# A ring of six units for the attention output x, its stores moved in SP's order, and two weight splits moved

## The chip, the cores and the metric

One core of one Trainium2 chip. The metric is device time in microseconds (us) of one execution. The kernel before takes 757.91 us (median of 3 runs, 756.81 to 760.41). The profiled execution took 758.03 us, of which the profile's span covers 756.2 us.

## The reference

Inputs q, k and v hold 2 batches of 8 heads with 768 tokens of 64 numbers. Three stages follow each other:

- attention per head: six hash bits per query and key (the signs of a product with proj); a score counts only where the two hashes agree; softmax over the scores, then the product with v;
- a first feed-forward: h = max(x w1, x w2, x w3) with 768 columns, then x = h w_out;
- a second one: h = x w_in with 2048 columns, ELU, then the product with the second w_out, 1536 x 512 results.

## The kernel before, in words

All products keep near-fp32 precision: each operand is split into a high part (rounded to fp32r, made by ACT) and a low part (the rest, made by POOL or DVE by a subtraction), and three matmuls make one product.

**Attention.** Sixteen heads go through a software pipeline of slots, written out by hand for each engine and numbered from -3 to 18 (line 99). Slot s has 12 steps. In it PE makes the scores of head s (lines 686 and 687), the row maxima of head s+1 (line 672; a reduction on DVE takes them, line 543), the value products of heads s-1 and s (lines 701 to 703). ACT takes each score block's exponential twice (lines 407 and 408), POOL makes the low half p_lo (line 340).

Heads are prepared in pairs. In an odd slot PE transposes q and k of the next pair (line 644). ACT and DVE split them (lines 370 and 480), and in the even slot that follows PE projects them to hashes (lines 656 to 658), DVE makes the bits from these (lines 491 and 494), and SP spreads everything over the operand buffers by DMA:

- line 285: high parts, two DMAs of 384 KB in the program's count; line 242: four more with low parts (`operands_2`). SP issues none of them before the scores of the head before are done and the low halves are made (`st_ready` and `lo_done`, lines 276 to 280);
- line 298: four DMAs with the bits, after `bits_done`. The first two are what the row maxima at the start of the next slot wait for (line 666).

**The output x.** A unit is half the tokens of a pair of heads, 128 x 384 numbers, and there are 16 units. ACT copies the value product of a head into x and its denominators into inv (`outcome`, lines 353 to 362). DVE divides unit s-2 at the end of slot s (`divide`, line 593, the last DVE instruction of a slot but for the last slots). In slot s+1 ACT and POOL split the unit (lines 446 and 346), and SP stores it to DRAM (`keep_x`, line 222), from where the feed-forward reads it once more. x is a ring of four units.

**SP's order in a slot** (`emit`, lines 253 to 300), strictly one after the other:

1. for slots 3 to 16, the store of unit s-3, which waits for DVE's division at the end of slot s-1;
2. the load of v for head s+1 (waits for v's low part and sum, lines 259 and 260);
3. in slot 12, six loads of w1 to w3; in even slots 0 to 10, four loads of q and k for the pair transposed in the next slot (line 233);
4. in even slots up to 12, the DMAs of lines 285, 242 and 298.

The last two units are stored in the feed-forward's part of SP's program (line 1235), before it waits for all stores (line 1238) and loads x again.

**Second feed-forward, the end of each batch** (p = 0 and 1). w_in's tiles are worked on in 8 groups; a batch's products with w_out are 30 steps, and step r needs the r-th row block of w_out split: ACT's `out_high(r)` (line 1422), then POOL's `out_low(r)` (line 1318), then PE (lines 1900 to 1902). In a group ACT makes `below` (line 1427), `exponent` (line 1432) and `g_high` (line 1437) for four tiles, and `out_high` for two steps. After the last group ACT splits steps 16 and 17 (line 1546), which PE takes next (line 1945).

Of the kernel before, what the change touches and what calls it, by code (L numbers as in the profile page):

```python
# [39 lines left out]
P = 128  # L40
# [15 lines left out]
RING = 3  # L56
FIRST_SLOT, LAST_SLOT = -3, HEADS + 2
KEPT = 8
LAG = T
EPS = 1e-9  # L60
EPS_HI = 2.0 ** -30
# [43 lines left out]
def wait(eng, sem, count):  # L105

    if count > 0:
        eng.wait_ge(sem, count)


def attention(nc, sems, q, k, v, proj, w1, w2, w3, xh, xl, raw, wh, wl, banks, w_loaded, w_split, w_ready, f_ready,
              o_read, xl_done, kept_x, x_kept):
    ctx = ExitStack()
    with ctx:
        def sb(name, shape, dt=FP32):
            return ctx.enter_context(nc.sbuf_tensor(name, shape, dt))
# [46 lines left out]
        p_lo = sb("p_lo", [P, KEPT, HALF], FP32R)  # L163
        half_max = sb("half_max", [P, 2, T, 2])
        row_max = sb("row_max", [P, 2, P])
        x = sb("x", [P, 4, HALF])
        inv = sb("inv", [P, 4, HALF])

        st_ps = [banks[:, i, :] for i in range(RING)]
# [52 lines left out]
        def keep_x(sp, unit):  # L222

            sp.wait_ge(x_done, unit + 1)
            sp.dma_start(kept_x[:, unit * HALF:(unit + 1) * HALF], x[:, unit % 4, :]).then_inc(x_kept, 16)

        def sync(sp):
            def load_qk(pair, par, index, heads=(0, 1)):

                wait(sp, t_ready, index)  # L230
                for dst, src, loaded in ((q_raw, q_v, q_in[par]), (k_raw, k_v, k_in[par])):
                    for a in heads:
                        sp.dma_start(dst[:, par, :, a, :], src[bass.ds(pair * 2 + a, 1), :, :, :].rearrange(
                            "h p t d -> p (h t) d")).then_inc(loaded, 16)

            def operands_2(heads, first):

                for a in range(first, 2):
                    slot = heads[a]
                    for dst, src in ((operands[slot][0:D, 2:4, :], parts[a * D:(a + 1) * D, 2:4, :]),  # L240
                                     (operands[slot][D:P, 2:4, :], parts[a * D:(a + 1) * D, 0:2, :])):
                        sp.dma_start(dst.bitcast(FP32), src.bitcast(FP32)).then_inc(spread2[a], 16)  # L242

            load_qk(0, 0, 0, heads=(0,))
            sp.wait_ge(consts, 1)
            for quad in range(2):
                dst = proj_raw[quad // 2 * D:(quad // 2 + 1) * D, quad % 2, QUAD * quad:QUAD * quad + 2 * BITS]
                sp.dma_start(dst.rearrange("p (a n) -> p a n", a=2),
                             proj.unsqueeze(1).to_broadcast([D, 2, BITS])).then_inc(proj_in, 16)
            sp.wait_ge(k_in[0], 32)  # L250
            load_qk(1, 1, 0)

            def emit(s):
                if 0 <= s.off - 3 < HEADS - 2:
                    keep_x(sp, s.count(1, -3))
                if s.has_max:

                    head = s.count(1, 1)
                    wait(sp, vl_done, s.count(1))
                    wait(sp, vsum_done, s.count(1))  # L260
                    sp.dma_start(v_raw[:, (s.off + 1) % 2, :, :],
                                 v_v[bass.ds(head, 1), :, :, :].rearrange("h p t d -> p (h t) d")
                                 ).then_inc(v_in[(s.off + 1) % 2], 16)
                if s.off == HEADS - 4:
                    for m in range(2):
                        for j, w in enumerate((w1, w2, w3)):
                            sp.dma_start(raw[:, m, j * DM:(j + 1) * DM].rearrange("p (t n) -> p t n", n=P),
                                         w[:, m * P:(m + 1) * P].rearrange("(t p) n -> p t n", p=P)
                                         ).then_inc(w_loaded[m], 16)
                if not s.odd and 0 <= s.off < HEADS - 4:  # L270

                    load_qk(s.count(0.5, 2), s.off // 2 % 2, s.count(1, 2))
                if s.has_hash:

                    split = s.count(1, 4)
                    wait(sp, st_ready, s.count(STEPS) if s.off >= 2 else 0)
                    if s.off == FIRST_SLOT + 1:
                        sp.wait_ge(hi_done, 2)
                    else:
                        sp.wait_ge(lo_done, split)  # L280
                    heads = [(s.off + 2 + a) % GROUP for a in range(2)]
                    for a, slot in enumerate(heads):
                        if s.off == FIRST_SLOT + 1 and a == 0:
                            continue
                        sp.dma_start(operands[slot][0:D, 0:2, :].bitcast(FP32),
                                     parts[a * D:(a + 1) * D, 1:3, :].bitcast(FP32)).then_inc(spread1[a], 16)
                    if s.off == FIRST_SLOT + 1:
                        sp.wait_ge(lo_done, split)
                    operands_2(heads, 1 if s.off == FIRST_SLOT + 1 else 0)
                    if s.off == FIRST_SLOT + 1:  # L290
                        sp.wait_ge(consts, 7)
                    if s.off == FIRST_SLOT + 3:
                        sp.wait_ge(consts, 14)
                    both = s.count(1, 4)
                    sp.wait_ge(bits_done, both)
                    for quad in range(2 if s.off == FIRST_SLOT + 1 else 0, 4):
                        at = quad % 2 * HALF
                        sp.dma_start(operands[heads[quad // 2]][D:D + 2 * BITS, 0:2, at:at + HALF].bitcast(FP32),
                                     bits[QUAD * quad:QUAD * quad + 2 * BITS, :, :].bitcast(FP32)
                                     ).then_inc(spread1[quad // 2], 16)  # L300

            all_slots(emit)

        def gpsimd(pool):
# [29 lines left out]
            def emit(s):  # L334
                for step in range(STEPS):
# [6 lines left out]
                    if s.has_split and step == X_AT:  # L342

                        pool.wait_ge(xh_done, s.count(1, -2))
                        out = bass.ds(s.count(HALF, -3 * HALF), HALF)
                        pool.tensor_tensor(xl[:, out], x[:, (s.off - 3) % 4, :], xh[:, out].bitcast(FP32),
                                           ALU.subtract).then_inc(xl_done, 1)

            all_slots(emit)
# [1 line left out]
        def scalar(act):  # L351

            def outcome(s, half):

                h = s.off - 1
                rows, unit = slice(h % 2 * D, h % 2 * D + D), h // 2 * 2 % 4 + half
                if h % 2 == 0 and half == 0:
                    wait(act, xl_done, s.count(1, -3))
                    wait(act, x_kept, s.count(16, -3 * 16))
                act.wait_ge(pv_ready, s.count(2, half - 1))  # L360
                act.activation(x[rows, unit, :], pv_ps[0:D, 0:HALF], ACT.Copy).then_inc(o_read, 1)
                act.activation(inv[rows, unit, :], pv_ps[D:P, 0:HALF], ACT.Copy).then_inc(o_read, 1)  # L362

            def high(s, x, n):
# [27 lines left out]
            def emit(s):  # L392
                for step in range(STEPS):
# [49 lines left out]
                                       ).then_inc(empty_done, 1)  # L443
                    if s.has_split and step == X_AT:
                        act.wait_ge(x_done, s.count(1, -2))
                        act.activation(xh[:, bass.ds(s.count(HALF, -3 * HALF), HALF)], x[:, (s.off - 3) % 4, :],
                                       ACT.Copy).then_inc(xh_done, 1)

            all_slots(emit)
# [1 line left out]
        def vector(dve):  # L451
# [138 lines left out]
            def divide(s):  # L590
                dve.wait_ge(inv_done, s.count(2, -2))
                unit = (s.off - 2) % 4
                dve.tensor_tensor(x[:, unit, :], x[:, unit, :], inv[:, unit, :], ALU.mult).then_inc(x_done, 1)

            def reciprocals(s, i):

# [247 lines left out]
def feed_forward(nc, sems, w1, w2, w3, w_out, w_in, w_out2, out, xh, xl, raw, wh, wl, banks, w_loaded, w_split,  # L844
# [3 lines left out]
    with ctx:  # L848
# [297 lines left out]
        def sync(sp):  # L1146
# [85 lines left out]

            sp.wait_ge(w_ready, CLASSIC)
            load_stage(0)
            for unit in range(HEADS - 2, HEADS):
                keep_x(sp, unit)
            sp.wait_ge(xl_done, HEADS)
            sp.wait_ge(x_kept, 16 * HEADS)
            load_x(0)
            load_x(1)  # L1240
            load_raw(0)
# [103 lines left out]
        def scalar(act):  # L1345
# [175 lines left out]
            for p in range(B):  # L1521
                for g in range(GROUPS):
# [9 lines left out]
                    act.wait_ge(x_ready, q + 1)  # L1532
                    below(4 * q, xzy(q, 0))
                    exponent(4 * q)
                    act.wait_ge(c22_done, q + 1)
                    below(4 * q + 1, c22)
                    steps_done(act, p * STEPS_R + (2 * g - 2 if g else -1))
                    g_high(4 * q, g1h[:, 0, :])
                    exponent(4 * q + 1)
                    act.wait_ge(c12_done, q + 1)  # L1540
                    below(4 * q + 2, c12)
                    g_high(4 * q + 1, g2h[:, 2 * g + 1, :])
                    exponent(4 * q + 2)
                    g_high(4 * q + 2, g2h[:, 2 * g, :])
                for r in range(2 * GROUPS, 2 * GROUPS + 2):
                    out_high(p * STEPS_R + r)
                last_tile(q)
                last_high(q)
                if p == 0:
# [401 lines left out]
def build(nc, q, k, v, proj, w1, w2, w3, w_out, w_in, w_out2, out):  # L1951
    with ExitStack() as ctx:
# [14 lines left out]
        w_loaded = [ctx.enter_context(nc.semaphore(f"w_loaded{j}")) for j in range(2)]  # L1967
        o_read = ctx.enter_context(nc.semaphore("o_read"))
        xl_done = ctx.enter_context(nc.semaphore("xl_done"))
        x_kept = ctx.enter_context(nc.semaphore("x_kept"))  # L1970
        kept_x = nc.dram_tensor("kept_x", (P, PAIRS * S), FP32, kind="Internal").ap()
        first = attention(nc, ctx, q, k, v, proj, w1, w2, w3, xh, xl, raw, wh, wl, banks, w_loaded, w_split, w_ready,
                          f_ready, o_read, xl_done, kept_x, x_kept)
# [50 lines left out]
```

## Time and profile before

| | |
|---|---|
| median of 3 runs | 757.91 us |
| profiled execution | 758.03 us, span 756.2 us, mean granted clock of TensorE 0.966 |
| busy share of the span | PE 94%, PEld 85%, DVE 63%, ACT 60%, POOL 52% |
| share of the last-ending chain | PE 75%, SP's queue 6%, ACT 5%, DMA 5%, DVE 3% |
| attention | about the first 330 us |

The profile gives times in us from the span's start. A row of the timeline has start, duration, engine, line, operation, written tile <- read tile, count of merged instructions and, in brackets, how long the engine had sat idle before and which instruction's end released it. Matmuls are pipelined: their rows overlap, and what counts is the distance of their starts. SPq is SP's sequencer issuing DMAs. "wl" and "wh" are names of buffers that attention uses for operand buffer 0 and for the parts of q and k.

### The profile page before, as it was taken

Reading aid. Unit: us, or ns where it says so; the run is one execution under the profiler, and the core shown is the slowest. Engines: PE = TensorE matmul, PEld = TensorE weight load, DVE = VectorE, ACT = ScalarE, POOL = GpSimd, SP = SyncE. Lnnn points to the kernel's source line nnn. Section 1 sums busy time; section 2 is a strip of 40 time slices with the busy share of each in tenths; the row PEclk is TensorE's granted clock in tenths of the full one; section 3 lists DMA queues with packets and bytes.
Section 4 is the critical chain, followed back from the end, with each engine's and each line's share of the span. In section 5 each row is a group of like instructions: output and inputs, shape, how many; then the busy total and the mean of one; then the engine's idle time right before and its main releaser. Section 6 shows DMA issues by size and latency. Waiting matters only on the chain.

```text
span 756.2 us, 10855 instructions
## 1 busy us (share of the span) xinstructions
PE 708.8 (94%) x3637; PEld 642.4 (85%) x3637; DVE 477.2 (63%) x811; ACT 450.0 (60%) x911; POOL 392.6 (52%) x353
## 2 busy tenths in 40 slices
PE   6899979797979698999999999999999999999998
PEld 5699969697969587888999998898999789999876
DVE  6768858586868578466767487455655754556510
ACT  4499968686868679542434235356666635566641
POOL 5378857676767668751699712012122671221272
PEclk8799989898989889999999999999999999999999
DMA  7746271818091900160255419845646535546141
GB/s 148 161 101 140 67 165 33 184 29 189 26 191 37 222 15 19 49 210 24 87 193 182 167 37 351 315 152 216 228 160 239 204 130 196 189 188 250 56 153 42
DMA packets 77150, 108.64 MB, mean 144 GB/s; under 512 B 30488, under 2 KB 57832, under 8 KB 77096
## 3 DMA queue, kind: packets, MB, share of 16 engines
q1 hardware_dynamic: 75240, 107.56, 47.0%
q10 hardware_dynamic: 1856, 0.40, 0.3%
q8 instruction: 29, 0.48, 0.3%
q14 instruction: 25, 0.20, 0.1%
HBM read 68.17 MB, written 20.97 MB: 118 GB/s over the span
## 4 chain that ended last, share of the span: by engine, by line
PE 75%; SPq 6%; ACT 5%; DMA 5%; DVE 3%; issue 3%; POOL 1%; ACTq 0%; POOLq 0%; DVEq 0%
PE banks L791 13%; PE banks L793 13%; PE banks L792 13%; PE banks L1902 5%; PE banks L1900 5%; PE banks L1901 5%; SPq L242 4%; DMA operands<-bits 3%; PE banks L672 3%; PE banks L701 3%; PE banks L702 3%; PE banks L703 3%; PE banks L686 2%; PE banks L687 2%; DMA wl<-bits 2%
## 5 line engine op out<-in xcount | busy, mean ns | idle before, releaser
L340 POOL TENSOR_TENSOR p_lo<-probs,p_hi 128x384 fp32r<-128x384 f32 x192 | 200.3, 1057 | 87.0 <-ACT p_hi L408 85.7
L1318 POOL TENSOR_TENSOR out_l<-out_raw,out_h 128x512 fp32r<-128x512 f32 x60 | 83.4, 1413 | 189.6 <-ACT out_h L1422 189.6
L543 DVE TENSOR_REDUCE half_max<-banks 128x1 f32<-128x384 f32 x192 | 99.6, 549 | 67.1 <-PE banks L672 65.8
L407 ACT ACTIVATE probs<-banks 128x384 f32<-128x384 f32 x192 | 94.7, 493 | 62.5 <-PE banks L687 55.8
L408 ACT ACTIVATE p_hi<-banks 128x384 fp32r<-128x384 f32 x192 | 94.6, 493 | 0.0
L791 PE MATMUL banks<-mix_hi,in_h 128*128 128x384 f32 x224 | 76.3, 341 | 0.2
L793 PE MATMUL banks<-mix_hi,in_l 128*128 128x384 f32 x224 | 75.3, 336 | 0.0
L792 PE MATMUL banks<-mix_lo,in_h 128*128 128x384 f32 x224 | 75.1, 335 | 0.0
L701 PE MATMUL banks<-p_hi,v_hi 128*128 128x384 f32 x192 | 68.0, 354 | 3.6 <-ACT inv L362 3.3
L703 PE MATMUL banks<-p_hi,v_lo 128*64 128x384 f32 x192 | 66.1, 344 | 0.0
L702 PE MATMUL banks<-p_lo,v_hi 128*128 128x384 f32 x192 | 65.8, 343 | 0.0
L672 PE MATMUL banks<-operands 96*128 96x384 f32 x144 | 45.6, 369 | 18.1 <-DMA operands<-bits 16.8
L686 PE MATMUL banks<-operands 128*128 128x384 f32 x144 | 52.7, 366 | 0.5 <-ACT p_hi L408 0.5
L687 PE MATMUL banks<-operands 128*128 128x384 f32 x144 | 50.0, 347 | 0.0
L600 DVE RECIPROCAL inv<-inv 128x192 f32<-128x192 f32 x32 | 42.6, 1339 | 9.2 <-ACT inv L362 9.2
L672 PEld LDWEIGHTS banks<-operands 96*128 96x128 f32 x144 | 28.4, 203 | 22.6 <-DMA operands<-bits 18.1
L791 PEld LDWEIGHTS banks<-mix_hi,in_h 128*128 128x128 f32 x224 | 42.0, 188 | 5.3 <-issue 1.3
L701 PEld LDWEIGHTS banks<-p_hi,v_hi 128*128 128x128 f32 x192 | 37.8, 197 | 8.6 <-ACT inv L362 7.3
L1422 ACT ACTIVATE out_h<-out_raw 128x512 fp32r<-128x512 f32 x60 | 34.9, 619 | 13.3 <-PE banks L1902 13.0
L792 PEld LDWEIGHTS banks<-mix_lo,in_h 128*128 128x128 f32 x224 | 42.1, 188 | 0.7
L793 PEld LDWEIGHTS banks<-mix_hi,in_l 128*128 128x128 f32 x224 | 42.0, 188 | 0.0
L1427 ACT ACTIVATE sums<-sums 128x384 f32<-128x384 f32 x48 | 25.1, 523 | 28.4 <-DVE sums L1769 17.4
(220 smaller groups left out, 1902.2 us busy)
## 6 DMA issues: line engine op xcount, KB each, us to landing
out_raw<-in_moe_w_out SPq DMA_DIRECT2D x60, 256.0 KB, 4.5
in_h<-kept_in SPq DMA_DIRECT2D x16, 896.0 KB, 4.5
in_l<-kept_in SPq DMA_DIRECT2D x16, 896.0 KB, 6.4
operands<-wh SPq DMA_DIRECT2D x36, 384.0 KB, 8.7
kept_in<-early_h SPq DMA_DIRECT2D x4, 896.0 KB, 3.6
wl<-wh SPq DMA_DIRECT2D x9, 384.0 KB, 7.9
v_raw<-in_v SPq DMA_DIRECT2D x16, 192.0 KB, 2.6
kept_x<-x SPq DMA_DIRECT2D x16, 192.0 KB, 1.9
```

What stands on the lines that cost most here:

```text
L340: pool.tensor_tensor(p_lo[:, at, :], probs[:, step % RING, :], p_hi[:, at, :].bitcast(FP32), ALU.subtract).then_inc(pl_done, 1)
L407: act.activation(probs[:, step % RING, :], scores, ACT.Exp, scale=SCALE)
L408: act.activation(p_hi[:, (STEPS * s.off + step) % KEPT, :], scores, ACT.Exp, scale=SCALE).then_inc(exp_done, 1)
L543: dve.tensor_reduce(half_max[:, m % 2, n // 2, n % 2:n % 2 + 1], bank[:, 0:HALF], AX.X, ALU.max).then_inc(mx_read, 1)
L672: pe.matmul(bank[:, 0:HALF], operands[m % GROUP][0:96, Q1, t * P:(t + 1) * P], operands[m % GROUP][0:96, K1, half:half + HALF], start=True ...
L701: pe.matmul(out, v_hi[:, h % 2, kt, :], p_hi[:, kept, :], start=(kt == 0), stop=False)
L702: pe.matmul(out, v_hi[:, h % 2, kt, :], p_lo[:, kept, :], start=False, stop=False)
L703: pe.matmul(pv_ps[0:D, 0:HALF], v_lo[:, h % 2, kt, :], p_hi[:, kept, :], start=False, stop=False).then_inc(pv_step, 1)
L791: pe.matmul(out, sh, mh, start=first, stop=False, skip_group_check=resumed)
L792: pe.matmul(out, sh, ml, start=False, stop=False, skip_group_check=resumed)
L793: last = pe.matmul(out, sl, mh, start=False, stop=final, skip_group_check=resumed)
L1318: pool.tensor_tensor(out_l[r % TILES_W][:], out_raw[r % TILES_W][:], out_h[r % TILES_W][:].bitcast(FP32), ALU.subtract).then_inc(out_lo, 1)
```

## The change

x becomes a ring of six units. SP no longer stores one unit at the head of each slot; in even slots, behind the loads of q and k and ahead of the DMAs of lines 285 to 298, it stores two units, those that were divided in slots s-3 and s-2 (one unit in slot 4). Thirteen units are stored that way, three in the feed-forward's part. Each pair of ring places has a semaphore of its own. In the last group of each batch, the two `out_high` calls move up among the other ACT instructions.

```diff
+RING_X = 6
+KEPT_EARLY = HEADS - 3
...
-        x = sb("x", [P, 4, HALF])
+        x = sb("x", [P, RING_X, HALF])
...
         def keep_x(sp, unit):
 
             sp.wait_ge(x_done, unit + 1)
-            sp.dma_start(kept_x[:, unit * HALF:(unit + 1) * HALF], x[:, unit % 4, :]).then_inc(x_kept, 16)
+            sp.dma_start(kept_x[:, unit * HALF:(unit + 1) * HALF], x[:, unit % RING_X, :]).then_inc(x_kept[unit % RING_X // 2], 16)
...
             def emit(s):
-                if 0 <= s.off - 3 < HEADS - 2:
-                    keep_x(sp, s.count(1, -3))
                 if s.has_max:
...
                     load_qk(s.count(0.5, 2), s.off // 2 % 2, s.count(1, 2))
+                if not s.odd:
+                    for unit in range(max(0, s.off - 5), min(s.off - 3, KEPT_EARLY)):
+                        keep_x(sp, unit)
                 if s.has_hash:
...
                 if h % 2 == 0 and half == 0:
-                    wait(act, xl_done, s.count(1, -3))
-                    wait(act, x_kept, s.count(16, -3 * 16))
+                    wait(act, xl_done, s.count(1, 1 - RING_X))
+                    wait(act, x_kept[h % RING_X // 2], 32 * (h // RING_X))
                 act.wait_ge(pv_ready, s.count(2, half - 1))
-                act.activation(x[rows, unit, :], pv_ps[0:D, 0:HALF], ACT.Copy).then_inc(o_read, 1)
+                act.activation(x[rows, at, :], pv_ps[0:D, 0:HALF], ACT.Copy).then_inc(o_read, 1)
...
-            for unit in range(HEADS - 2, HEADS):
+            for unit in range(KEPT_EARLY, HEADS):
                 keep_x(sp, unit)
             sp.wait_ge(xl_done, HEADS)
-            sp.wait_ge(x_kept, 16 * HEADS)
+            for j in range(RING_X // 2):
+                sp.wait_ge(x_kept[j], 32 * len(range(2 * j, HEADS, RING_X)))
...
                     below(4 * q, xzy(q, 0))
                     exponent(4 * q)
+                    if g == GROUPS - 1:
+                        out_high(p * STEPS_R + 2 * g + 2)
                     act.wait_ge(c22_done, q + 1)
...
                     exponent(4 * q + 1)
+                    if g == GROUPS - 1:
+                        out_high(p * STEPS_R + 2 * g + 3)
                     act.wait_ge(c12_done, q + 1)
...
-                for r in range(2 * GROUPS, 2 * GROUPS + 2):
-                    out_high(p * STEPS_R + r)
                 last_tile(q)
```

The other lines put `% RING_X` in place of `% 4` where x is read (lines 346, 446 and 593).

## Rows read from the trace of the kernel before

**Rows 1.** The page: TensorE's granted clock in 40 slices of the span, tenths.
```profile
PEclk8799989898989889999999999999999999999999
```

**Rows 2.** The page: chain that ended last, shares by line.
```profile
PE banks L791 13%; PE banks L793 13%; PE banks L792 13%; PE banks L1902 5%; PE banks L1900 5%; PE banks L1901 5%; SPq L242 4%; DMA operands<-bits 3%; PE banks L672 3%; PE banks L701 3%; PE banks L702 3%; PE banks L703 3%; PE banks L686 2%; PE banks L687 2%; DMA wl<-bits 2%
```

**Rows 3.** Waits over the whole span: total us, times, longest.
```profile
PE banks L672 <- DMA operands<-bits: 16.8, 4, 6.7
...
PE banks L672 <- DMA wl<-bits: 10.9, 2, 5.6
...
PEld banks L1900 <- POOL out_l L1318: 2.8, 2, 1.4
```

**Rows 4.** Waits of SP's queue.
```profile
SPq L225 <- DVE x L593: 161.3, 11, 22.1
```

**Rows 5.** Timeline of PE: first row maxima of slots 2, 3, 4, 5, 14.
```profile
58.19 0.51 PE L672 MATMUL banks<-operands 96*128 96x384 f32 x2
...
73.60 0.52 PE L672 MATMUL banks<-wl 96*128 96x384 f32 x2
...
88.68 0.51 PE L672 MATMUL banks<-operands 96*128 96x384 f32 x2
...
109.65 1.01 PE L672 MATMUL banks<-operands 96*128 96x384 f32 x2 [5.33 <-DMA operands<-bits]
...
280.81 0.51 PE L672 MATMUL banks<-operands 96*128 96x384 f32 x2
```

**Rows 6.** Timeline of SP's queue: slot 2, then slot 4.
```profile
57.73 0.53 SPq L285 DMA_DIRECT2D wl<-wh  x1
...
69.01 1.74 SPq L298 DMA_DIRECT2D wl<-bits  x2
...
89.63 0.33 SPq L225 DMA_DIRECT2D kept_x<-x  x1
90.05 0.38 SPq L261 DMA_DIRECT2D v_raw<-in_v  x1
...
93.25 1.27 SPq L285 DMA_DIRECT2D operands<-wh  x2
...
100.83 4.55 SPq L298 DMA_DIRECT2D operands<-bits  x4
```

**Rows 7.** Timeline of DVE around slot 4.
```profile
76.33 0.66 DVE L529 TENSOR_TENSOR v_lo<-v_raw,v_hi 128x384 fp32r<-128x384 f32 x1
...
87.41 0.96 DVE L480 TENSOR_TENSOR wh<-banks,wh 128x768 fp32r<-128x768 f32 x1
...
89.05 0.56 DVE L593 TENSOR_TENSOR x<-x,inv 128x384 f32<-128x384 f32 x1
...
98.79 0.67 DVE L494 TENSOR_SCALAR bits<-banks,k_above,k_times 128x384 fp32r<-128x384 f32 x1
```

**Rows 8.** Stretches: length, then busy us of each engine, PE clock, DMA share, GB/s.
```profile
73.60:88.68 15.08, 14.98 (x90) 14.08 (x90) 13.42 (x23) 14.80 (x34) 13.16 (x14) 1.00 0.09 28
...
109.65:115.90 6.25, 6.25 (x22) 5.96 (x23) 2.27 (x5) 1.90 (x4) 1.00 (x1) 0.50 0.01 3
...
69.40:74.10 4.70, 4.70 (x31) 4.48 (x30) 4.57 (x8) 3.96 (x11) 4.48 (x6) 1.00 0.21 35
```

**Rows 9.** The page: DMA issues, KB each and median us to landing.
```profile
kept_x<-x SPq DMA_DIRECT2D x16, 192.0 KB, 1.9
```

**Rows 10.** Timeline of ACT, POOL and PE at the first batch's last group.
```profile
586.74 0.53 ACT L1427 ACTIVATE sums<-sums 128x384 f32<-128x384 f32 x1 [1.09 <-DVE sums L1769]
...
588.77 0.53 ACT L1427 ACTIVATE sums<-sums 128x384 f32<-128x384 f32 x1 [0.68 <-DVE sums L1773]
...
591.29 1.14 ACT L1422 ACTIVATE out_h<-out_raw 128x512 fp32r<-128x512 f32 x2
...
591.98 2.51 POOL L1318 TENSOR_TENSOR out_l<-out_raw,out_h 128x512 fp32r<-128x512 f32 x2 [5.16 <-ACT out_h L1422]
...
593.31 0.50 PE L1900 MATMUL banks<-out_h,g1h 128*128 128x512 f32 x1 [0.95 <-POOL out_l L1318]
```

More of the change, by code:

```diff
@@ L345, in emit @@
                         out = bass.ds(s.count(HALF, -3 * HALF), HALF)
-                        pool.tensor_tensor(xl[:, out], x[:, (s.off - 3) % 4, :], xh[:, out].bitcast(FP32),
+                        pool.tensor_tensor(xl[:, out], x[:, (s.off - 3) % RING_X, :], xh[:, out].bitcast(FP32),
                                            ALU.subtract).then_inc(xl_done, 1)
@@ L355, in outcome @@
                 h = s.off - 1
-                rows, unit = slice(h % 2 * D, h % 2 * D + D), h // 2 * 2 % 4 + half
+                rows, unit, at = slice(h % 2 * D, h % 2 * D + D), h // 2 * 2 % 4 + half, h // 2 * 2 % RING_X + half
                 if h % 2 == 0 and half == 0:
-                    wait(act, xl_done, s.count(1, -3))
-                    wait(act, x_kept, s.count(16, -3 * 16))
+                    wait(act, xl_done, s.count(1, 1 - RING_X))
+                    wait(act, x_kept[h % RING_X // 2], 32 * (h // RING_X))
                 act.wait_ge(pv_ready, s.count(2, half - 1))
-                act.activation(x[rows, unit, :], pv_ps[0:D, 0:HALF], ACT.Copy).then_inc(o_read, 1)
+                act.activation(x[rows, at, :], pv_ps[0:D, 0:HALF], ACT.Copy).then_inc(o_read, 1)
                 act.activation(inv[rows, unit, :], pv_ps[D:P, 0:HALF], ACT.Copy).then_inc(o_read, 1)
@@ L445, in emit @@
                         act.wait_ge(x_done, s.count(1, -2))
-                        act.activation(xh[:, bass.ds(s.count(HALF, -3 * HALF), HALF)], x[:, (s.off - 3) % 4, :],
+                        act.activation(xh[:, bass.ds(s.count(HALF, -3 * HALF), HALF)], x[:, (s.off - 3) % RING_X, :],
                                        ACT.Copy).then_inc(xh_done, 1)
@@ L592, in divide @@
                 unit = (s.off - 2) % 4
-                dve.tensor_tensor(x[:, unit, :], x[:, unit, :], inv[:, unit, :], ALU.mult).then_inc(x_done, 1)
+                at = (s.off - 2) % RING_X
+                dve.tensor_tensor(x[:, at, :], x[:, at, :], inv[:, unit, :], ALU.mult).then_inc(x_done, 1)
             def reciprocals(s, i):
@@ L1969, in build @@
         xl_done = ctx.enter_context(nc.semaphore("xl_done"))
-        x_kept = ctx.enter_context(nc.semaphore("x_kept"))
+        x_kept = [ctx.enter_context(nc.semaphore(f"x_kept{j}")) for j in range(RING_X // 2)]
         kept_x = nc.dram_tensor("kept_x", (P, PAIRS * S), FP32, kind="Internal").ap()
```

## The prediction

> **What bounds the kernel now.** I read the page's shares first: PE lies under 75% of the last-ending chain, so time is to be had only where PE stands still or its clock is down. The row of granted clock shows where: dips in the slices of attention alone, and full speed after it [rows 1]. The chain by line then holds two things that are not PE: SP issuing line 242 and the DMAs that bring the bits [rows 2]. The waits give their size: PE waited 16.8 + 10.9 us for bits, in six waits, at line 672 [rows 3]; 0.2 us belong to an early slot, 27.5 us to the starts of slots 5, 7, 9, 11 and 13. SP in turn waited 161.3 us for DVE's division, eleven times [rows 4]. PE's timeline shows one such stall, 5.33 us ahead of slot 5, and none ahead of slot 3 [rows 5]. That is the comparison on which the forecast rests: slot 2 runs SP's list with no store in it, slots 4 to 12 with one.
>
> **SP's order in the even slots.** In slot 4 SP is held at the store until the division, which starts at 89.05 [rows 7]; it issues the store at 89.63, then v and the four q and k loads, and only at 93.25 the first spread [rows 6]. What the spreads themselves need is there earlier: the low half of k ends at 87.41 + 0.96 = 88.37 [rows 7], and row maxima of the new slot, which follow the last scores, start at 88.68 [rows 5]. So the store and what is queued behind it cost SP 93.25 - 88.4 = 4.85 us.
>
> With the change, the v load waits only for v's low part, made at 76.33 to 76.99 in slot 3 [rows 7], and a sum that is older. The q and k loads wait for transposes three slots back, and the stores for divisions two and three slots back. All seven issues of the new list (one v, four q and k, two stores; in slot 4 one) thus end while slot 3 runs; so do their transfers, in a stretch where the DMA engines are 0.09 busy [rows 8]. SP then stands ready at 88.37. Slot 12 has six weight loads in place of q and k, under the same cover. An odd slot's list is the v load alone, which comes earlier and delays nobody.
>
> **When the bits land.** The bits are ready at 98.79 + 0.67 = 99.46 [rows 7], against their issue at 100.83 [rows 6]: SP alone can gain only 1.4 us. The larger part is behind the issue. Landing is bounded from both sides. In slot 4 PE went on 109.65 - 100.83 = 8.8 us after the first bits issue, with four spreads still in the queue. In slot 2, where the spreads had begun 11.3 us before the bits (57.73 and 69.01), PE went on at 73.60 without a wait, so 4.6 us were enough [rows 5, 6]; and the DMA engines were only 0.21 busy while those bits moved [rows 8]. After the change spreads begin 99.5 - 88.4 = 11.1 us ahead of the bits, as in slot 2, so I take 4.6 us: bits at 104.1. PE is free for them at 109.65 - 5.33 = 104.32. The stall goes to zero with little to spare; at 8.8 us, 4.0 us of it would stay.
>
> **What an undisturbed slot takes.** Slots 2 and 3 together take 88.68 - 58.19 = 30.49 us [rows 5]. Slots 4 to 13 are five such pairs; before they take 280.81 - 88.68 = 192.13 us, and after it 5 x 30.49 = 152.45. That is a gain of 39.7 us: 27.5 of stall, and 12.2 of slow clock behind the stalls. What is late next is ACT, busy 14.80 of the 15.08 us of slot 3 where PE is busy 14.98 [rows 8], so I credit nothing below that length.
>
> The slow clock has a price by itself. After the stall the granted clock is 0.50, the 1.2 GHz level, for 6.25 us [rows 8]. The difference of slots above leaves 12.2 / 5 = 2.4 us for it per stall. The Trainium skill (TensorE: Matmul & The Clock Gate, "HAM oscillation") counts half of the throttled time as lost. By that the loss is 3.1 us a stall, 15.6 in all, and the gain of the first part 43.1 in place of 39.7. I go by the slots, since ACT is a second bound there.
>
> **The smaller edits.** Two more ring units take 3 KB of each partition and no instruction. ACT's wait for x's low part is looser than before. Its wait for a store is for one issued a slot and more before. Behind that wait stand all exponentials of the odd slot, and PE behind them, so it would cost one for one if it were late; I price it at nothing. Thirteen stores stand in the slots and three in the feed-forward's part, one more there than before; it is covered because SP waits on for the last unit anyway. Three waits in place of one on the stores cost no more than the last of them.
>
> **The last group.** PE stood 0.95 us for POOL's step 16 [rows 10], once per batch; the weight loads' wait shows the same two times [rows 3]. ACT's split starts at 591.29. Its two new places come just ahead of idle stretches of 1.09 and 0.68 us (before 586.74 and 588.77), and one split takes half of 1.14 = 0.57 [rows 10]. So both are hidden, and POOL, idle for 5.16 us, is done with both steps before PE asks. Gain 2 x 0.95 = 1.9; from 0 (the last tile's low half is late next) to 2.8 [rows 3].
>
> **Sum.** 758.03 - 39.7 - 1.9 = 716.4 us. The profiled execution is 0.1 us above the median, which I neglect.
>
> **The rivals.**
>
> *The clock gives back its full half.* With the page's price as a mechanism here, each slow stretch of 6.25 us returns 3.1 us, if slot 3 is not the floor of an odd slot. 758.0 - 27.5 - 15.6 - 1.9 = 713. For it: PE's 14.98 of 15.08 leaves the floor to PE. Against: ACT's 14.80.
>
> *Bits a little late.* If landing takes 5.5 to 6.5 us, 0.7 to 1.7 us of stall stay in each of five slots. The clock would hold, as it does at the 0.95 us stall of the last group [rows 1, 10]. Time 720 to 725. For it: the margin of 0.2 us. Against: slot 2.
>
> *Bits are slow by themselves.* If 8.8 us belong to these DMAs and not to the queue, 4.0 us of each stall stay, and the clock still falls: 5 x 1.4 + 1.9 = 8.9 gained, 749 us. Against: slot 2, plainly.
>
> *The change does not free SP.* If the v load's condition came only at a slot's end, SP would be as late as before; stalls and clock stay, and only the last group gains: 756, no difference that can be measured. Against: the low part of v ends 11 us ahead.
>
> *Slower.* The same late SP, with two stores ahead of the spreads in place of one. The extra store costs its issue, 90.05 - 89.63 = 0.42 us [rows 6], and up to its landing, 1.9 us [rows 9]: 2.3 us in each of five slots, 11.6 in all, so 758.0 + 11.6 - 1.9 = 768. The Trainium skill (DMA: Bandwidth & Descriptors, "Queues, rings and completion order") says that a DMA's semaphore lands only after every earlier write of that DMA engine, so a store would hold up the spreads' count until it has landed. No row here shows it apart. It decides from the point at which SP reaches the stores less than about 2 us ahead of 88.4; by [rows 7] it is some 8 us ahead.
>
> **How the numbers follow.** Forecast 0.78, full clock 0.07, bits a little late 0.08, bits slow 0.02, SP not freed 0.02, slower 0.03. The forecast itself spans 714 to 720 by its own bounds (the last group 0 to 2.8; slot 13 has no transposes and may be a little shorter). From 711 to 724 the first two cases and most of the third are in. A measurement of this kernel can tell 0.5%, some 3.8 us, from no change. Faster by more: 0.78 + 0.07 + 0.08 + 0.02 = 0.95; within: 0.02; slower: 0.03.
>
> **What would show it.** In the changed profile SP's spreads of an even slot start within 0.5 us of the end of the low half of k; no wait of PE for bits longer than 1 us; no dip of the granted clock past the first 60 us; pairs of slots of 30 to 31 us; no wait of line 1900 for POOL. I am wrong if ACT's copy into x waits for a store, if PE waits for ACT for more than 2 us in an odd slot, or if pairs stay above 33 us.

## The result and the profile after

The changed kernel takes 720.11 us (median of 5 runs, 718.53 to 721.17) against 757.91 before: a ratio of 0.9492, 95% interval 0.9468 to 0.9516. The forecast was 716.4, with 711 to 724 as its range. The profiled execution took 720.11 us, its span 718.3.

The page first: TensorE's granted clock and the chain's shares by engine. The dips that [rows 1] shows in the slots of attention are gone (the first slices of the row are another matter, see the last section). SP's queue, 6% of the chain before, has left it, and of the DMAs' 5% there is 1% left.

```profile
PEclk9999999999999999999999999999999999999999
...
PE 79%; ACT 9%; DVE 4%; issue 4%; POOL 3%; DMA 1%; SPq 0%; ACTq 0%; POOLq 0%; DVEq 0%
```

The waits of SP's queue, which answer to [rows 4]. SP still waits for divisions, 41.0 us, but only for those of the last five units; what it waits for in the even slots is the low half of k (line 483).

```profile
SPq L283 <- DVE wh L483: 41.6, 6, 7.7
SPq L227 <- DVE x L597: 41.0, 5, 13.9
```

PE's timeline, the first row maxima of slots 2, 3, 4, 5 and 14, as in [rows 5] (line 676 is 672 of before). No bracket stands behind slot 5.

```profile
60.96 0.51 PE L676 MATMUL banks<-operands 96*128 96x384 f32 x2
...
76.38 0.52 PE L676 MATMUL banks<-wl 96*128 96x384 f32 x2
...
91.46 0.51 PE L676 MATMUL banks<-operands 96*128 96x384 f32 x2
...
106.94 0.51 PE L676 MATMUL banks<-operands 96*128 96x384 f32 x2
...
243.94 0.51 PE L676 MATMUL banks<-operands 96*128 96x384 f32 x2
```

Slot 4 to slot 14 takes 243.94 - 91.46 = 152.48 us; before it was 192.13. Slot 2, which the change doesn't touch, begins 2.77 us later than before (60.96 against 58.19).

SP's issues around slot 4 against [rows 6]: the store stands at 82.90, in slot 3, and the spreads begin at 91.21.

```profile
82.90 0.73 SPq L227 DMA_DIRECT2D kept_x<-x  x1
91.21 1.17 SPq L288 DMA_DIRECT2D operands<-wh  x2
92.42 6.45 SPq L244 DMA_DIRECT2D operands<-wh  x4
102.27 3.38 SPq L301 DMA_DIRECT2D operands<-bits  x4
```

DVE's timeline has the low half of k, ending at 90.18 + 0.96 = 91.14:

```profile
90.18 0.96 DVE L483 TENSOR_TENSOR wh<-banks,wh 128x768 fp32r<-128x768 f32 x1
```

In the last group of the first batch, PE no longer waits for POOL [rows 10]; it waits 0.32 us for DVE. The rows are ACT's second moved split, POOL's part of it, DVE's ELU beside it, and PE:

```profile
551.45 0.62 ACT L1427 ACTIVATE out_h<-out_raw 128x512 fp32r<-128x512 f32 x1
...
552.14 1.30 POOL L1323 TENSOR_TENSOR out_l<-out_raw,out_h 128x512 fp32r<-128x512 f32 x1 [0.61 <-ACT out_h L1427]
...
552.34 1.52 DVE L1601 SCALAR_TENSOR_TENSOR g_sb<-sums 128x384 f32<-128x384 f32 x1
...
560.15 0.47 PE L1907 MATMUL banks<-out_h,g1h 128*128 128x512 f32 x1 [0.32 <-DVE g1l L1607]
```

From slot 14 to the end of the span the kernel took 756.2 - 280.81 = 475.4 us before and takes 718.3 - 243.94 = 474.4 now. So the span's 37.9 us are: 39.65 gained in slots 4 to 13, 1.0 after them, and 2.8 lost ahead of slot 2.

### The profile page after: what moved, and what is told of

Same layout as the page of the kernel before. It is cut to its first block, busy times and chain, and to the rows that moved or that the text cites. A ratio compares the mean times of both kernels' runs of the same rounds, so it can differ in the third digit from the quotient of the medians.

```text
span 718.3 us, 10855 instructions
## 1 busy us (share of the span) xinstructions
PE 699.2 (97%) x3637; PEld 633.5 (88%) x3637; DVE 478.0 (67%) x811; ACT 448.7 (62%) x911; POOL 392.0 (55%) x353
## 4 chain that ended last, share of the span: by engine, by line
PE 79%; ACT 9%; DVE 4%; issue 4%; POOL 3%; DMA 1%; SPq 0%; ACTq 0%; POOLq 0%; DVEq 0%
PE banks L795 14%; PE banks L797 14%; PE banks L796 13%; PE banks L1909 5%; PE banks L1908 5%; PE banks L1907 5%; PE banks L705 4%; ACT probs L410 3%; PE banks L707 3%; PE banks L706 3%; PE banks L676 3%; PE banks L690 3%; PE banks L691 3%; ACT p_hi L411 2%; POOL p_lo L343 2%
## 5 line engine op out<-in xcount | busy, mean ns | idle before, releaser
L705 PE MATMUL banks<-p_hi,v_hi 128*128 128x384 f32 x192 | 66.2, 345 | 4.0 <-ACT inv L365 3.7
L706 PE MATMUL banks<-p_lo,v_hi 128*128 128x384 f32 x192 | 63.9, 333 | 0.0
L690 PE MATMUL banks<-operands 128*128 128x384 f32 x144 | 51.3, 356 | 0.5 <-ACT p_hi L411 0.5
L691 PE MATMUL banks<-operands 128*128 128x384 f32 x144 | 48.7, 338 | 0.0
L676 PE MATMUL banks<-operands 96*128 96x384 f32 x144 | 43.0, 349 | 2.6 <-DMA operands<-bits 1.3
L705 PEld LDWEIGHTS banks<-p_hi,v_hi 128*128 128x128 f32 x192 | 36.2, 188 | 9.3 <-ACT inv L365 8.1
L1317 POOL TENSOR_TENSOR slot_l<-stage,slot_h 128x768 fp32r<-128x768 f32 (+1 forms) x12 | 27.4, 2302 | 21.5 <-ACT slot_h L1372 21.4
```

The costliest lines, as they stand in the source:

```text
L690: pe.matmul(out, head[:, K1, t * P:(t + 1) * P], head[:, Q1, half:half + HALF], start=True, stop=False)
L705: pe.matmul(out, v_hi[:, h % 2, kt, :], p_hi[:, kept, :], start=(kt == 0), stop=False)
L706: pe.matmul(out, v_hi[:, h % 2, kt, :], p_lo[:, kept, :], start=False, stop=False)
```

## The experiments

### Each part alone

`x_alone` is the changed kernel with the two splits where they were before; `splits_alone` is the kernel before with only the splits moved.

> The ring and SP's order alone, the two weight splits where they were. Theory: all of the 39.7 us of the attention stays gained, and the 0.95 us wait of PE at step 16 of each batch is back. The last stretch of the changed kernel is 1.4 us shorter than before (2 x 0.7), so 721.5 us, with slot 4 to slot 14 again 152.5 us. Rival, that the splits carry part of the gain in another way: more than 724. It also shows the start a second time: slot 2's first row maxima at 58.2 us as before or at 61.0 as in the changed kernel; theory (the start varies from run to run, this part of the program is the same): anything between; rival (the new semaphores or tiles make it later): 61.0 again.

> The kernel before with only the two weight splits moved. Theory: 2 x 0.7 us gained, 756.5; PE's wait for POOL at step 16 is gone and one of about 0.3 us for DVE's last low half stands in its place. My forecast's value was 1.9 gained, 756.0. Rival: nothing, 757.9. Stalls for bits as before, 5.3 to 5.5 us. Start: slot 2 between 58.2 and 61.0 us.

`x_alone` took 721.23 us, ratio 0.9485 (0.9452 to 0.9518). Its slot 4 begins at 88.61, its slot 14 at 241.14: 152.53 us. The whole attention gain is there without the splits. Its slot 2 begins at 58.13, with the same program up to there that begins it at 60.96 in the changed kernel; so the ring and the new order do not by themselves make that start late. That its time is not 3 us lower has two reasons in its trace: the splits are missing (1.4), and a dip of the clock near 260 us, which the changed kernel's trace has not, made the stretch from slot 14 to the first feed-forward's first unit 47.1 us long in place of 45.5.

`splits_alone` takes 757.79 us, beside 760.08 for the kernel before in the same comparison: a ratio of 0.9972 (0.9951 to 0.9993), so a gain of 2.1 us with an interval of 0.5 to 3.7. The splits alone gain a little, and the interval does not reach zero. PE waits as in the changed kernel:

```profile
597.95 0.47 PE L1902 MATMUL banks<-out_h,g1h 128*128 128x512 f32 x1 [0.27 <-DVE g1l L1602]
```

### The ring without the order

`ring_only` is the changed kernel with SP's old order:

```diff
             def emit(s):
+                if 0 <= s.off - 3 < KEPT_EARLY:
+                    keep_x(sp, s.count(1, -3))
                 if s.has_max:
...
-                if not s.odd:
-                    for unit in range(max(0, s.off - 5), min(s.off - 3, KEPT_EARLY)):
-                        keep_x(sp, unit)
```

> The changed kernel with SP's old order: one store at the head of each slot, ring of six. Theory: the ring itself is worth nothing, only SP's order is; stalls of 4.6 to 6.7 us and the slow clock are back, 756 to 757 (the splits' 1.4 us gained). Rival, the looser waits of ACT on the ring are part of the gain: under 750.

758.62 us, beside 759.89 for the kernel before: ratio 0.9987 (0.9964 to 1.0009). PE's row ahead of slot 5 has its bracket back:

```profile
110.81 1.01 PE L675 MATMUL banks<-operands 96*128 96x384 f32 x2 [5.73 <-DMA operands<-bits]
```

So the ring by itself gains nothing that can be measured; as the 1.4 us of the splits are in this kernel too, a loss of a microsecond is not excluded. That the ring is what allows the order is read from the program, in which a copy into x has to wait for the store of the unit that lay there; no run tries the new order with four units.

### What in SP's list was late

Three kernels put one piece of the list back ahead of the spreads. `one_store_late` stores one unit per slot with its wait for the division, behind the loads:

```diff
                     load_qk(s.count(0.5, 2), s.off // 2 % 2, s.count(1, 2))
-                if not s.odd:
-                    for unit in range(max(0, s.off - 5), min(s.off - 3, KEPT_EARLY)):
-                        keep_x(sp, unit)
+                if 0 <= s.off - 3 < KEPT_EARLY:
+                    keep_x(sp, s.count(1, -3))
```

> Ring of six, one store per slot that waits for the division as before, but behind the v, q and k loads. Theory (what counts is how late the spreads start, and the q and k loads ahead of them): the spreads of slot 4 start some 1.6 us later than in the changed kernel (division and one store), the DMA engines are done with them as much later, and 1 to 2 us of stall stay in each of five slots with the clock holding: 725 to 730. Rival A, there is more margin than 0.2 us: no stall, 720. Rival B, the wait for the division is the whole cost and the loads none: as before, 756.

`stores_ahead` moves the two early stores behind the wait for the low halves:

```diff
-                if not s.odd:
+                if not s.odd and not s.has_hash:
                     for unit in range(max(0, s.off - 5), min(s.off - 3, KEPT_EARLY)):
                         keep_x(sp, unit)
...
                     else:
                         sp.wait_ge(lo_done, split)
+                    for unit in range(max(0, s.off - 5), min(s.off - 3, KEPT_EARLY)):
+                        keep_x(sp, unit)
                     heads = [(s.off + 2 + a) % GROUP for a in range(2)]
```

> The changed kernel with its two stores issued behind the wait for the low halves, straight ahead of the spreads, in slots 4 to 12. This is the price of the forecast's slower case by itself. Theory: two issues (0.8 to 1.1 us) and 384 KB more ahead of the spreads (some 2 us at 200 GB/s) put the spreads 2 to 3 us later; 2 to 3 us of stall in each of five slots, 730 to 735 if the clock holds, 742 to 747 if it falls behind such a stall. Rival, stores cost only their issue: 0.8 us a slot, 720 to 724.

`loads_ahead` does the same with the q and k loads of slots 4 to 10, and leaves the stores early:

```diff
-                if not s.odd and 0 <= s.off < HEADS - 4:
+                if s.off in (0, 2):
 
                     load_qk(s.count(0.5, 2), s.off // 2 % 2, s.count(1, 2))
...
                     else:
                         sp.wait_ge(lo_done, split)
+                    if not s.odd and 4 <= s.off < HEADS - 4:
+                        load_qk(s.count(0.5, 2), s.off // 2 % 2, s.count(1, 2))
                     heads = [(s.off + 2 + a) % GROUP for a in range(2)]
```

> The changed kernel with the four q and k loads of slots 4 to 10 issued behind the wait for the low halves, straight ahead of the spreads; the stores stay early. Theory, after the runs so far (two stores there cost nothing, the division 0.2 to 1.6 us): it was these loads, by 2.6 us of SP's issue and by 768 KB ahead of the spreads in the DMA engines. Spreads start 2.6 us late, the stalls of slots 5 to 11 return at 3 to 4.5 us each with the slow clock behind them, slot 12 has none: 4 x (3.7 + 2.4) = 24 us above the changed kernel, 740 to 748. Rival, only SP's issue counts and the DMA engines take it in: 1.5 us of stall in four slots, clock holding, 724 to 728.

SP's queue ahead of slot 4's spreads, and then PE's timeline at the first row maxima of slot 5, both of `one_store_late`:

```profile
90.46 0.33 SPq L227 DMA_DIRECT2D kept_x<-x  x1
90.89 1.17 SPq L287 DMA_DIRECT2D operands<-wh  x2
```

PE's:

```profile
105.35 0.62 PE L675 MATMUL banks<-operands 96*128 96x384 f32 x2 [0.18 <-DMA operands<-bits]
```

The same two views of `stores_ahead`, SP's queue first:

```profile
90.41 0.34 SPq L227 DMA_DIRECT2D kept_x<-x  x1
90.79 1.17 SPq L290 DMA_DIRECT2D operands<-wh  x2
```

PE's:

```profile
106.14 0.52 PE L678 MATMUL banks<-operands 96*128 96x384 f32 x2
```

And of `loads_ahead`:

```profile
88.35 1.30 SPq L235 DMA_DIRECT2D q_raw<-in_q  x2
89.71 1.33 SPq L235 DMA_DIRECT2D k_raw<-in_k  x2
91.08 1.29 SPq L290 DMA_DIRECT2D operands<-wh  x2
```

PE's, with the stall that is left:

```profile
106.93 0.62 PE L678 MATMUL banks<-operands 96*128 96x384 f32 x2 [2.69 <-DMA operands<-bits]
```

Set out by how late the spreads of slot 4 start after that slot's first row maxima, and by the time from the issue of the first bits to the landing of the two transfers that PE waits for (all in us; stalls ahead of slots 5, 7, 9, 11 and 13; landings of slots 4, 6, 8, 10 and 12; the last columns are slot 4 to slot 14 and the median). The landing is the time at which the last count of these transfers reaches its semaphore, by the trace's semaphore events.

| kernel | spreads late by | stalls | bits land after | slots 4 to 13 | time |
|---|---|---|---|---|---|
| changed | -0.25 | none | 3.3, 3.3, 3.5, 3.3, 3.3 | 152.5 | 720.1 |
| stores_ahead | 0.12 | none | 3.5, 3.8, 3.6, 4.6, 3.6 | 152.4 | 720.6 |
| one_store_late | 1.38 | 0.18, 0.52, 0.29, 1.56, 0.12 | 5.0, 5.3, 5.1, 6.4, 4.9 | 156.5 | 724.1 |
| loads_ahead | 2.47 | 2.69, 2.89, 4.35, 3.00, none | 7.5, 7.7, 9.1, 7.8, 3.3 | 170.0 | 739.8 |
| before | 4.57 | 5.33, 5.55, 4.60, 5.39, 6.70 | 8.8, 8.2, 8.1, 8.5, 8.8 | 192.1 | 757.9 |

For `stores_ahead` the rival was right, and better: two stores straight ahead of the spreads cost no time. There is more room than my 0.2 us: in the changed kernel the bits land 1.2 to 1.4 us before PE takes them. The two stores use some of it up. In four of the slots 0.9 to 1.2 us are left, in slot 10 of this trace only 0.04 us (197.78 against 197.82). `one_store_late` came 1 us under its theory's range, and its stalls are shorter than the 1 to 2 us expected, but for one.

The wait for the division is a small part of the old loss: with it alone, 4.0 of the 39.7 us come back. The q and k loads ahead of the spreads bring back 17.5 us; `loads_ahead` fell just under the range expected of it, and the slow clock stands behind two of its four stalls only. Part of the old loss is in neither kernel: the pair of slots 12 and 13 took 39.3 us before and takes 30.3 us in the changed kernel, and in slot 12 the loads ahead of the spreads are those of w1 to w3, which no run put back by themselves. In the other four pairs 30.6 us were lost before, and the two kernels bring back 21.5 us of them. So division and loads together cost more than their sum, as the lateness adds up and, in the kernel before, the clock falls behind every stall.

### Issue or transfer

The loads delay the spreads by SP's issues, and they fill the DMA engines. `loads_between` has them between the spreads and the bits, where SP has over 3 us to spare:

```diff
-                if not s.odd and 0 <= s.off < HEADS - 4:
+                if s.off in (0, 2):
 
                     load_qk(s.count(0.5, 2), s.off // 2 % 2, s.count(1, 2))
...
                     operands_2(heads, 1 if s.off == FIRST_SLOT + 1 else 0)
+                    if not s.odd and 4 <= s.off < HEADS - 4:
+                        load_qk(s.count(0.5, 2), s.off // 2 % 2, s.count(1, 2))
```

> The changed kernel with the four q and k loads of slots 4 to 10 issued between the spreads and the bits. SP has over 3 us without work there, so neither the spreads nor the bits are issued later, and only what lies in the DMA engines ahead of the bits grows, by 768 KB. It parts the two halves of the loads' price. Theory A, the DMA engines take what is issued in order and the bits wait there: 768 KB are some 3.8 us at 200 GB/s, less about 1.2 us of margin: stalls of 2 to 3 us ahead of slots 5, 7, 9 and 11, 728 to 735, or up to 742 where the clock falls. Theory B, what counts is SP's late issue alone: no stall, 718 to 721.

734.28 us, ratio 0.9676 (0.9641 to 0.9712), inside theory A's range, with stalls of 2.28, 2.40, 1.95 and 2.06 us. But the premise of the expectation failed, and theory A's range was met largely by another way. SP's queue around slot 4:

```profile
89.08 1.19 SPq L288 DMA_DIRECT2D operands<-wh  x2
90.31 6.48 SPq L244 DMA_DIRECT2D operands<-wh  x4
96.83 3.38 SPq L235 DMA_DIRECT2D q_raw<-in_q  x2
100.26 3.20 SPq L235 DMA_DIRECT2D k_raw<-in_k  x2
103.50 3.40 SPq L303 DMA_DIRECT2D operands<-bits  x4
```

The same loads that take 0.65 us each to issue in `loads_ahead`, ahead of the spreads, take 1.6 to 1.7 us each on average behind them. The bits were ready on DVE at 100.11 and were issued at 103.50. So an issue takes SP longer while transfers of 384 KB are still under way; the spreads themselves show the same, 1.6 us each for the four of line 244 behind two of 0.6.

The landings tell the two halves apart. In the four slots the bits were issued 3.4, 2.5, 3.5 and 2.6 us after they were ready, against 0.03 in the changed kernel, and landed 3.7, 4.8, 3.3 and 4.3 us after that, against 3.3 to 3.5. Of 14.5 us of lateness in the four slots some 11.8 are late issue and 2.7 slower landing; the stalls are 8.7 us of it, and the rest falls into the room.

In `loads_ahead` the bits of slot 4 are ready at 99.39 and issued at 99.42, but land 7.5 us after that in place of 3.3. Its spreads start 2.7 us later than in the changed kernel, and in `one_store_late` spreads that start 1.6 us later moved the landing by 1.7. So by estimate some 2.7 of the 4.2 us go with the late start, which is SP's issue of the loads, and 1.5 with the 768 KB in the DMA engines. By these figures the issue is the larger part in either place, and a late spread is not needed for a stall.

### A better place for the second split

`second_split_later` puts the second split behind the last group's third high half:

```diff
                     exponent(4 * q + 1)
-                    if g == GROUPS - 1:
-                        out_high(p * STEPS_R + 2 * g + 3)
                     act.wait_ge(c12_done, q + 1)
...
                     g_high(4 * q + 2, g2h[:, 2 * g, :])
+                    if g == GROUPS - 1:
+                        out_high(p * STEPS_R + 2 * g + 3)
```

> The changed kernel with the second of the two moved splits put behind the last group's third high half. In the changed kernel POOL's second split lies beside DVE's ELU of the second tile, which took 1.52 us there in place of 0.55, and PE then waits 0.32 us for DVE's last low half. Theory (the two slow each other when they meet): the ELU is back at 0.55, no wait of PE at steps 16 and 17, 0.3 us less per batch, 0.6 in all, under what the time can tell. Rival, the ELU was late for another reason: it stays at 1.5 us and the wait stays.

> The changed kernel once more, unchanged. Theory: the first slots vary from run to run (slot 2's first row maxima between 58 and 61 us in the six traces so far, with no edit ahead of them), so this trace has another start than 60.96, while slot 4 to slot 14 again takes 152.5 us; time 717 to 721. Rival: 60.96 again, which would make the later start a property of the changed kernel.

> The kernel with the second split later once more, on the chip of the next comparison. Theory: 1.1 us under the changed kernel, as its last group was 0.53 and 0.55 us shorter in the first trace: 717.5 to 719.5, and slot 14 to the end again 473.2 us. Rival, that was chance: 720 and 474.3.

In the first trace of `second_split_later`, DVE's timeline shows the ELU back at 0.54 us:

```profile
551.56 0.54 DVE L1601 SCALAR_TENSOR_TENSOR g_sb<-sums 128x384 f32<-128x384 f32 x1
```

POOL's split now starts well after it, and no wait of PE is left there:

```profile
554.88 1.30 POOL L1323 TENSOR_TENSOR out_l<-out_raw,out_h 128x512 fp32r<-128x512 f32 x1 [4.12 <-ACT out_h L1427]
```

718.08 us, ratio 0.9451 (0.9426 to 0.9476); the second time 717.89, ratio 0.9453 (0.9434 to 0.9472). The changed kernel repeated beside the first of them took 719.63, ratio 0.9469 (0.9443 to 0.9495), with 152.5 us from slot 4 to slot 14 again. From slot 14 to the end the first trace of it takes 716.4 - 243.16 = 473.2 us and the second 716.1 - 242.89 = 473.2, the repeated changed kernel 717.8 - 243.53 = 474.3. So it is 1.1 us better than the changed kernel, 0.55 per batch and not the expected 0.3. The time itself hardly tells them apart, but the two stretches do, twice. It is the fastest kernel of this study.

`changed_again` has its slot 2 at 60.59, near the first 60.96; `later_again` has 59.85, near 60.25. So two repeats do not bear out the expectation that the start varies from run to run as much as from kernel to kernel, and its rival, a later start that belongs to the changed kernel as a whole, is not ruled out. What is known of the start is in the last section.

## Why the prediction was right, point by point

**SP's order.** Right to a tenth: spreads start 0.07 us after the low half of k, and all early issues end in the slot before.

**The bits.** Right in the outcome: they are issued at 102.27, as soon as they are ready (101.57 + 0.67 = 102.24 on DVE), and PE goes on 4.67 us later without a wait. The size of the landing was off: slot 2 could only show that 4.6 us are enough, and the bits land 3.3 us after their issue (8.8 in the kernel before). So the room is 1.4 us in slot 4, not 0.2.

**Pairs of slots.** Five times slots 2 and 3 gave 152.45 us; it is 152.48. That it fits to 0.03 us is partly luck: four of the pairs take 30.54 to 30.58 us and the last one 30.25, as slot 13 is shorter, which the forecast had named. The stalls of the kernel before add up to 27.57 us, which leaves 12.1 us for the slow clock, as forecast. Odd slots are no shorter than slot 3: slot 5 takes 15.07 us, with PE busy 14.91 and ACT 14.80, so these rows don't tell which of the two sets the length.

The Trainium skill (TensorE: Matmul & The Clock Gate, "HAM oscillation") counts half of the slow stretch as lost. The forecast put 15.6 us on that and set it aside with ACT as a second bound. That step was wrong: it took the 6.25 us of slot 5 for all five stretches. The other four, in the kernel before, are shorter (length, busy time and instructions of PE, its weight loads, DVE, ACT and POOL, granted clock, share of the DMA engines, GB/s):

```profile
148.81:153.44 4.63, 4.63 (x16) 4.35 (x17) 1.41 (x3) 1.57 (x3) 0.64 (x1) 0.50 0.03 8
186.28:190.99 4.71, 4.71 (x17) 4.42 (x18) 1.49 (x3) 1.57 (x3) 0.72 (x1) 0.50 0.04 15
224.58:228.54 3.96, 3.96 (x14) 3.77 (x15) 1.02 (x2) 0.92 (x3) 0.00 (x0) 0.50 0.02 6
263.85:269.50 5.65, 5.65 (x18) 5.36 (x19) 2.95 (x6) 1.74 (x4) 1.05 (x2) 0.50 0.02 5
```

The five are 25.2 us together, half of which is 12.6, beside the 12.1 that the slots leave. By that the trace agrees with the page to 0.5 us, the rival with the full half lies 0.4 us from the forecast and not 3.4, and ACT as the reason for a smaller price is not shown.

**The edits priced at nothing.** Right within what can be measured: `ring_only` shows no clear gain and no clear loss, and no trace has ACT's copy into x waiting for a store. One small loss comes with the ring: 0.3 us, see the sum.

**The last group.** The mechanism was right and the size was off. Forecast 1.9; the way from the last group's first copy to the next batch's fell from 627.35 - 580.98 = 46.37 to 590.10 - 544.42 = 45.68 us, 0.7 a batch, 1.4 in all. The step that failed is "both are hidden": ACT's places were free, but POOL's second split came to lie beside DVE's ELU of the second tile, which took 1.52 us in place of 0.55. That made the last tile's low half late, which the forecast had named as next. `second_split_later`, which keeps the two apart, gains another 0.55 us a batch.

**The sum.** 720.1 is 3.7 us above the forecast. Of that 2.8 lie ahead of slot 2, where nothing was changed, and 0.5 in the splits. Of the rest, 0.3 us are one group of the first batch, 11.84 us long in place of 11.55. Every trace of a kernel with the ring of six has it, `ring_only` too; the kernel before and `splits_alone` have not. So it comes with the ring, and its cause was not traced.

**The rivals.** "Bits slow by themselves" and "SP not freed" are out by the rows above. The slower case priced an extra store ahead of the spreads at up to 2.3 us a slot. `stores_ahead` has two stores there, though on an SP that is not late. With 1.2 to 1.4 us of room, a price of 2.3 us would have left a stall of about 1 us in every slot, and there is none, so the price was too high. The slower case itself, a late SP with two stores, was not built. The Trainium skill (DMA: Bandwidth & Descriptors, "Queues, rings and completion order") says that a transfer's count lands only after every earlier write of its DMA engine. These runs can't show that for a store: in slot 4 of `stores_ahead` the store is issued at 90.41 and has landed 1.86 us later, long before the bits are issued at 101.47.

## What to carry to other kernels

One queue that issues in order is a schedule: read what stands behind each wait in it, and move work whose own conditions are old ahead of the waits that come late. The wait named in the profile was the store's, but what stood behind it weighed more: four loads, 768 KB together, between the wait and the urgent transfers cost 17.5 us by themselves, the wait for the division 4.0. Where a slot of the same trace runs without the disturbance, its length is a good forecast of the change, 152.45 against 152.48 us here. And a stretch that is read once and multiplied by five is to be read five times: the slow stretches here were 3.96 to 6.25 us long.

## What the runs showed that was not expected

- **The start varies by 2.8 us.** Slot 2 begins between 58.13 and 60.96 us in twelve traces, with the same program ahead of it. PE's twelve first projections tell the traces apart. In five traces, with slot 2 at 58.13 to 59.00, they follow each other in 0.17 us; in both traces of the changed kernel, at 60.59 and 60.96, in 0.32 us; in the other five, at 58.97 to 60.25, some or all of them in 0.32. That is the 2.4 and the 1.2 GHz level: in `stores_ahead` the granted clock reads 0.50 from 9.20 to 12.07 us, and the projections there are 0.32 us apart. At the first row maxima of all, shortly after, 1.69 of the 2.77 us between the changed kernel and the kernel before are there (14.57 against 12.88). Here are the first of them in PE's timeline, in the kernel before:

```profile
9.04 0.34 PE L657 MATMUL banks<-wh,proj_lo 128*128 128x384 f32 x1
9.22 0.34 PE L658 MATMUL banks<-wh,proj_hi 128*128 128x384 f32 x1
```

and in the changed one:

```profile
9.33 0.52 PE L661 MATMUL banks<-wh,proj_lo 128*128 128x384 f32 x1
9.65 0.52 PE L662 MATMUL banks<-wh,proj_hi 128*128 128x384 f32 x1
```

  The granted clock of that stretch reads 1.00 in both profiles, so there the distance of the matmuls is to be trusted and not the clock's column. What sets the level at the start is open. Two traces of one kernel lay within 0.4 us of each other, but so did traces of different kernels (58.13 in both `x_alone` and `loads_ahead`), so the kernel alone is not shown to set it.

- **A stall of 1.56 us left the clock alone, one of 2.28 did not.** The first is `one_store_late` ahead of slot 11, the second `loads_between` ahead of slot 5; the rows are the stretches behind them (from, to, length, busy time and instructions of PE, its weight loads, DVE, ACT and POOL, granted clock, share of the DMA engines, GB/s). `loads_ahead` has stalls of 2.69 and 2.89 us without a dip, and of 3.00 with one, so the length of the stall alone doesn't decide.

```profile
200.30:203.34 3.04, 3.04 (x19) 2.93 (x20) 1.71 (x4) 1.98 (x5) 1.35 (x2) 1.00 0.17 62
```

  and of `loads_between`, with the clock at 0.67:

```profile
107.26:111.56 4.30, 4.30 (x20) 4.07 (x21) 2.20 (x4) 1.57 (x3) 1.52 (x2) 0.67 0.21 56
```

- **POOL's split holds up a DVE instruction that reads SBUF alone.** The ELU of the second tile, which reads and writes SBUF alone, took 1.50 to 1.53 us beside POOL's split of 1.30 in both batches of every kernel with both splits moved to the first places, and 0.54 to 0.55 in the two traces with the second split later. The ELU of the first tile has one input in PSUM ("banks"). In the same group of the changed kernel it lies wholly beside another of POOL's splits, the second of the two merged in this row, and takes its 0.55 us:

```profile
547.72 2.55 POOL L1323 TENSOR_TENSOR out_l<-out_raw,out_h 128x512 fp32r<-128x512 f32 x2 [9.02 <-ACT out_h L1427]
...
549.13 0.55 DVE L1601 SCALAR_TENSOR_TENSOR g_sb<-sums,banks 128x384 f32<-128x384 f32 x1 [1.42 <-ACT sums L1437]
```

  So it is not enough that the two engines meet: the two ELUs are of one line and one shape and differ in what they read. The slowed one ended 0.42 us after POOL's split did (553.86 against 553.44). POOL's split itself took 1.30 us beside the ELU and 1.30 without it.
